# A changed work order, a simpler first head and no low parts on VectorE in the first dense unit

## The chip, the cores and the metric

The kernel runs on one core of a Trainium2 chip. The metric is the device time of one execution in microseconds (us). TensorE multiplies, VectorE, ScalarE and GpSimd do elementwise work, SyncE issues most of the DMAs. In the rows the engines are called PE (TensorE; PEld is its weight load), DVE (VectorE), ACT (ScalarE), POOL (GpSimd) and SP (SyncE); a name with a q, as SPq, is the queue of that engine.

## The reference

```python
# attention, 16 heads (2 x 8) of 768 x 64
mask = q_bucket[:, :, :, None] == k_bucket[:, :, None, :]   # buckets: 6 sign bits of q @ proj and k @ proj
scores = np.where(mask, scale * q @ k.T, -1e9)
attn = exp(scores - max) / (sum + 1e-9)
x = (attn @ v) as 1536 x 512
# four experts, hidden 1024
x = sum_e p[:, e] * (relu(x @ w1[e]) @ w2[e])
# dense layer, hidden 2048
h = x @ w_in
g = where(h >= 1, h, where(h <= -1, 0, (h + 1) ** 2 / 4))
out = g @ w_out
```

## The kernel before

Every large product is made from high and low parts: a 32-bit operand is rounded to a high part by ScalarE, and another engine subtracts it from the original, which gives the low part. Three products of parts (high x high, high x low, low x high) are added in PSUM.

The first stage is the attention, 96 steps of 128 query rows, six steps to a head. A step goes through the engines as follows: TensorE makes scores (L833, L836; two halves of 384 columns, first q x k, then q x k with the mask rows), VectorE finds the row maximum (L1064, `find_max`), ScalarE exponentiates (L1243), GpSimd normalises (L1416), TensorE turns blocks of the result (L848, `turn`), ScalarE and VectorE split the turned blocks (L1254, L1073), and TensorE multiplies with v (L861, `attend`). A score step waits until the scores two steps before have been exponentiated, since there are two sets of score banks. The order of each engine in this stage comes from a table, `LAGS`: each piece of work has a due time in steps, `attention_order()` sorts all pieces by it into `ORDER`, and every engine walks `ORDER` and takes its own pieces. The first unit of the expert stage (`product`, `combine`, `high_hidden`, `low_hidden`, and the preparation of its weights and of x) is planned into the end of the same list.

The mask of a head needs its sign bits. `project` multiplies q and k by proj (L801), `mask_bits` on VectorE compares (L1053), and `mask_rows` scales the bits into the mask operand: on VectorE for heads 0 and 1 (L886), on GpSimd later (L1399). For the heads from 2 on, k and q are loaded into one tile (`load_qk`), split by ScalarE (`high_qk`, L1236) and by GpSimd (`scale_k` L1389, `low_qk` L1394), and the parts are moved by DMA to their places (`move_high`, `move_low`). Heads 0 and 1 are prepared without moves. For head 0 the halves of k and q are loaded twice, to partitions 0 to 63 (`TOP`) and 64 to 127 (`BOTTOM`), by eight DMAs (L615, L617, L1199); SyncE issues six of them, ScalarE two, and GpSimd issues those of proj and flips. ScalarE makes the high parts over all 128 partitions at once, VectorE the low ones, and the second half of q comes as a piece of its own (`first_queries`). The projection of head 0 is in three pieces, so that the first k x q products of two score steps (`early_score`, L808) run ahead of the mask bits of the second half of q. The mask rows come in two halves. Head 1 is loaded twice as well, by four DMAs (L638), and VectorE's three pieces for it (`second_low`, L1033, L1036, L1041) stand among the first `find_max` pieces. Early on SyncE also issues the loads of heads 2 and 3, of identity, and of the experts' probabilities; GpSimd's first work is the sum of these (`sum_experts`, L1376 to L1381).

Behind the attention come 16 units, eight of experts (the first one planned in as said) and eight dense ones. A unit has 84 matmuls of seven products (L730) for each of two pairs, with VectorE combining them in PSUM (L940), and then the second product (L769). ScalarE takes the hidden tiles to high parts. In a dense unit ScalarE makes relu and square (L1177, L1179), VectorE limits (L952), ScalarE makes the high part (L1184), and GpSimd the low part (L1333, `low_g`) in the order of tiles. GpSimd also makes the low parts of the unit's weights (L1307, and L1328 for `w2`) and, in expert units, adds the gated result (L1343). Only in unit 8, the first dense one, does VectorE make the low parts of the first two hidden tiles (`early_low_g`, L956), placed by `split_hidden` behind its limiting of the tiles 1 and 2. VectorE's `combine(8, 1, U2)` stands in that unit behind all the limiting of pair 0. The second product of a unit starts on TensorE (`second(s, 0, 0)`) only once the low parts of the four tiles of pair 0 are done.

## Time and profile before

| | |
|---|---|
| median of 3 runs | 1001.74 us (999.13 to 1002.03) |
| profiled execution | 1002.49 us |
| its span in the trace | 1000.7 us |
| TensorE busy | 979.8 us (98%) |
| VectorE busy | 715.6 us (72%) |
| ScalarE busy | 561.4 us (56%) |
| GpSimd busy | 757.9 us (76%) |

The span is what the trace shows, from the first to the last instruction; 1.8 us of the profiled execution's time lie around it. A busy share is an average over stages that differ: the attention takes about the first quarter of the span, the expert units the next half, the dense units the last quarter.

### The profile page before, as it was taken

What the parts mean: (1) busy time and instruction counts of PE and PEld (TensorE: products, weight loads), DVE (VectorE), ACT (ScalarE), POOL (GpSimd) and SP (SyncE); (2) the same over time, 40 slices, a digit from 0 to 9 for tenths busy, and PEclk for the clock granted to TensorE, in tenths of its full rate; (3) what the DMA queues carried; (4) which work ended last, traced back from release to release, by engine and by line L of the source; (5) the groups of instructions that cost most, each with busy time, mean ns of one, the idle gap of its engine ahead of it and who ended that gap; (6) DMA issues with size and microseconds to landing.
All of it is one profiled execution on the core that took longest, in us unless ns stands there. A gap on an engine that the chain in (4) does not pass through costs nothing.

```text
span 1000.7 us, 16795 instructions
## 1 busy us (share of the span) xinstructions
PE 979.8 (98%) x5600; PEld 946.3 (95%) x5600; DVE 715.6 (72%) x1185; ACT 561.4 (56%) x1268; POOL 757.9 (76%) x839
## 2 busy tenths in 40 slices
PE   5999999999999999999999999999998999999998
PEld 4999999998999999999999999999997998899987
DVE  6999999998665556656766555666678567876664
ACT  5899999997243332434424333243446655876653
POOL 5799899995257866679865787667988778897773
PEclk8999999999999999999999999999999999999999
DMA  6645565410422112220242211222112212122131
GB/s 158 156 121 130 140 166 130 120 48 1 148 85 84 43 43 85 84 85 30 63 141 85 85 45 41 84 86 84 40 46 84 75 52 72 56 85 85 43 105 64
DMA packets 41446, 84.57 MB, mean 85 GB/s; under 512 B 4113, under 2 KB 6801, under 8 KB 41361
## 3 DMA queue, kind: packets, MB, share of 16 engines
q1 hardware_dynamic: 41104, 83.29, 27.7%
q8 instruction: 46, 0.75, 0.3%
q14 instruction: 40, 0.32, 0.1%
q10 hardware_dynamic: 160, 0.20, 0.1%
q0 software_dynamic: 96, 0.00, 0.0%
HBM read 63.79 MB, written 3.17 MB: 67 GB/s over the span
## 4 chain that ended last, share of the span: by engine, by line
PE 83%; POOL 9%; issue 3%; DVE 2%; DMA 1%; SPq 1%; ACT 1%; POOLq 0%; ACTq 0%; DVEq 0%
PE psum L769 40%; PE psum L730 34%; POOL probs L1416 3%; PE psum L861 3%; PE psum L848 3%; POOL kq_raw L1394 2%; PE psum L833 1%; PE psum L836 1%; PE psum L801 1%; POOL kq_raw L1389 1%; POOL w_lo L1307 1%; DVE probsT_lo L1073 0%; DMA p_raw<-in_domain_probs 0%; POOL km_ops L1399 0%; POOL v_ops L1404 0%
## 5 line engine op out<-in xcount | busy, mean ns | idle before, releaser
L730 PE MATMUL psum<-x_parts,w_hi 128*128 128x384 f32 x1344 | 341.8, 335 | 3.7 <-DVE u L940 3.7
L730 PEld LDWEIGHTS psum<-x_parts,w_hi 128*128 128x128 f32 x1344 | 242.9, 188 | 4.6 <-issue 4.0
L730 PE MATMUL psum<-x_parts,w_lo 128*128 128x384 f32 x672 | 224.9, 335 | 0.0
L1307 POOL TENSOR_TENSOR w_lo<-w_sums,w_hi 128x256 fp32r<-128x256 f32 x192 | 149.2, 783 | 61.9 <-ACT w_hi L1131 61.9
L1307 POOL TENSOR_TENSOR w_lo<-w_raw,w_hi 128x256 fp32r<-128x256 f32 x144 | 117.2, 814 | 95.8 <-ACT w_hi L1131 95.7
L769 PE MATMUL psum<-h_hi,w_hi 128*128 128x384 f32 x512 | 171.0, 334 | 0.0
L769 PE MATMUL psum<-h_lo,w_hi 128*128 128x384 f32 x512 | 171.0, 334 | 0.0
L769 PE MATMUL psum<-h_hi,w_lo 128*128 128x384 f32 x512 | 171.0, 334 | 0.0
L1159 ACT ACTIVATE a_b<-psum 128x384 f32<-128x384 f32 x48 | 23.4, 487 | 203.0 <-PE psum L730 203.0
L987 DVE TENSOR_TENSOR gated_tmp<-psum,gate 128x384 f32<-128x384 f32 x112 | 62.1, 556 | 92.5 <-PE psum L769 77.5
L1328 POOL TENSOR_TENSOR w_lo<-w_raw,w_hi 128x512 fp32r<-128x512 f32 x96 | 122.0, 1311 | 7.0 <-ACT w_hi L1139 7.0
L730 PEld LDWEIGHTS psum<-x_parts,w_lo 128*128 128x128 f32 x672 | 126.3, 188 | 0.0
L1343 POOL TENSOR_TENSOR x<-x,gated_tmp 128x384 f32<-128x384 f32 x112 | 118.4, 1061 | 2.7 <-DVE gated_tmp L987 2.7
L1168 ACT ACTIVATE h_hi<-psum 128x384 fp32r<-128x384 f32 x128 | 62.5, 490 | 95.8 <-DVE psum L940 95.8
L1131 ACT ACTIVATE w_hi<-w_sums 128x256 fp32r<-128x256 f32 x192 | 75.1, 405 | 66.5 <-issue 64.4
L1073 DVE TENSOR_TENSOR probsT_lo<-psum,probsT_hi 128x512 fp32r<-128x512 f32 x144 | 96.0, 683 | 10.6 <-ACT probsT_hi L1254 9.5
L1416 POOL TENSOR_SCALAR probs<-probs,row_weight,row_even 128x768 f32<-128x768 f32 x96 | 95.4, 1004 | 3.7 <-DVE row_weight L1069 2.0
L769 PEld LDWEIGHTS psum<-h_hi,w_hi 128*128 128x128 f32 x512 | 96.1, 188 | 0.0
L769 PEld LDWEIGHTS psum<-h_lo,w_hi 128*128 128x128 f32 x512 | 96.1, 188 | 0.0
L769 PEld LDWEIGHTS psum<-h_hi,w_lo 128*128 128x128 f32 x512 | 96.1, 188 | 0.0
L1064 DVE TENSOR_REDUCE row_negmax<-psum 128x1 f32<-128x770 f32 x96 | 91.0, 948 | 2.6 <-PE psum L836 2.3
L1254 ACT ACTIVATE probsT_hi<-psum 128x512 fp32r<-128x512 f32 x144 | 83.3, 598 | 16.1 <-PE psum L848 10.4
(110 smaller groups left out, 2011.9 us busy)
## 6 DMA issues: line engine op xcount, KB each, us to landing
w_raw<-in_w SPq DMA_DIRECT2D x30, 1024.0 KB, 5.1
w_raw<-in_w_in SPq DMA_DIRECT2D x8, 1024.0 KB, 5.2
w_raw<-in_w_out SPq DMA_DIRECT2D x8, 1024.0 KB, 5.3
v_raw<-in_v SPq DMA_DIRECT2D x16, 192.0 KB, 2.4
gate<-gate_dram SPq DMA_DIRECT2D x2, 1536.0 KB, 7.2
out<-x SPq DMA_DIRECT2D x12, 256.0 KB, 4.1
kq_raw<-in_kT SPq DMA_DIRECT2D x13, 192.0 KB, 3.1
kq_raw<-in_qT SPq DMA_DIRECT2D x13, 192.0 KB, 3.4
```

What stands on the lines that cost most here:

```text
L730: done = e.matmul(psum[:, bank, 0:HALF], left, right, start=t == 0 and n == 0, stop=t == HK - 1 and n == 2)
L769: done = e.matmul(psum[:, bank, 0:HALF if expert else BANK], left, right, start=pair == 0 and n == 0 and i == 0, stop=pair == 1 and n == 1 ...
L987: e.tensor_tensor(gated_tmp[:, at % GATED_TMP, :], ps, gate_view(s, half), ALU.mult).then_inc(gated, 1)
L1064: e.tensor_reduce(row_negmax[:, i:i + 1], psum[:, bank:bank + 2, 0:HALF + 1], AXES.XY, ALU.max, negate=True).then_inc(negmax_done, 1)
L1073: e.tensor_tensor(turned_view(u, probsT_lo), turn_psum(("turn", key)), turned_view(u, probsT_hi).bitcast(F32), ALU.subtract).then_inc(turn ...
L1131: e.activation(w1_hi[:, m, k, :, :], a_raw(m, k), ACT.Copy).then_inc(w1_high_done, 1)
L1168: e.activation(hidden_view(h_hi, m, n), tile_bank(s, m, n), ACT.Relu).then_inc(hidden_high, 1)
L1254: e.activation(turned_view(u, probsT_hi), turn_psum(("turn", key)), ACT.Copy).then_inc(turned_high, 1)
L1307: e.tensor_tensor(w1_lo[:, m, k, :, :], a_raw(m, k), w1_hi[:, m, k, :, :].bitcast(F32), ALU.subtract).then_inc(w1_low_done, 1)
L1328: e.tensor_tensor(w2_lo[:, t, :], w2_raw[:, t, :], w2_hi[:, t, :].bitcast(F32), ALU.subtract).then_inc(w2_low_done, 1)
L1343: e.tensor_tensor(piece, piece, gated_tmp[:, at % GATED_TMP, :], ALU.add).then_inc(acc_added, 1)
L1416: e.tensor_scalar(probs[:, i % PROBS, :], probs[:, i % PROBS, :], row_weight[:, i:i + 1], row_even[:, i:i + 1], ALU.mult, ALU.add).then_in ...
```

## The change

Three things are changed.

1. Unit 8 is treated as every other dense unit: GpSimd makes all low parts (`low_by_vector` and `early_low_g` are gone), and VectorE's `combine(8, 1, U2)` moves ahead of its limiting of the last tile.
2. k and q of heads 0 and 1 are loaded once, to `TOP`; the parts that live in `BOTTOM` are made from there. SyncE issues the DMAs of proj and flips among the first ones, GpSimd none. `early_score`, `first_queries`, the third projection piece and the half of the mask rows are gone: head 0 is projected in two pieces of four matmuls, its mask rows are one operation of 768 columns, and then the scores follow. VectorE's preparation of proj stands inside `first_operands`, behind the k parts of the first half.
3. The table `LAGS` has other values for most stages. For the start this gives VectorE the order first_operands 0 and 1, second_low 0, mask_bits 00 and 01, mask_rows 0, second_low 1 and 2, find_max 0 and 1, invert_experts, find_max 2; GpSimd the order scale_k 2, low_qk 2, sum_experts, scale_k 3, low_qk 3, normalise_experts, find_unmatched 0, normalise 0; ScalarE has high_qk 2 and 3 ahead of the first exponentiate. TensorE's order is that of before from score 5 to turn 136, VectorE's nearly so; ScalarE's and GpSimd's have many small swaps, as split_weights or a high_turned by a place or two. At the end low_x 4 moves on VectorE ahead of find_max 94, and the first product of unit 0 ahead of turn 137.

```diff
-        "first_head": [-5.69, -5.54, -5.39, -5.24, -5.19, -0.99, -0.89],
-        "second_load": -5.89,
-        "second_high": [-3.82, -3.62, -1.98],
-        "second_low": [1.84, 1.9, 1.95],
+        "first_head": [-4.63, -4.53, -4.43, -4.33, -4.23],
+        "second_load": -5.44,
+        "second_high": [-3.61, -3.41, -2.92],
+        "second_low": [-4.56, -4.08, -3.98],
...
             for half in range(2):
-                for rows in (TOP, BOTTOM):
-                    e.dma_start(first_raw[rows, 1, columns(half)], kT[0][:, columns(half)]).then_inc(first_k_loaded[half], 16)
-            for rows in (TOP, BOTTOM):
-                e.dma_start(first_raw[rows, 0, columns(1)], qT[0][:, columns(1)]).then_inc(first_q_loaded[1], 16)
+                e.dma_start(first_raw[TOP, 1, columns(half)], kT[0][:, columns(half)]).then_inc(first_k_loaded[half], 16)
+                if half == 0:
+                    for rows in (TOP, BOTTOM):
+                        e.dma_start(proj_raw[rows, :], proj).then_inc(proj_loaded, 16)
+            e.dma_start(flips[:], flip).then_inc(flips_loaded, 16)
...
-                        for rows in (TOP, BOTTOM):
-                            e.dma_start(second_raw[n][rows, :], src[1]).then_inc(loaded, 16)
+                        e.dma_start(second_raw[n][TOP, :], src[1]).then_inc(loaded, 16)
...
-                elif stage == "early_score":
-
-                    i = key[0]
-                    for half in range(2):
-                        e.matmul(psum[:, score_bank(i) + half, 0:HALF], q_ops[:, 0, P * i:P * i + P], k_ops[:, 0, columns(half)],
-                                 start=True, stop=False)
...
-            def early_low_g(s, n):
-                e.wait_ge(g_high, tile_count(s, 0, n))
-                e.tensor_tensor(hidden_view(h_lo, 0, n), g_tmp[:, (tile_count(s, 0, n) - 1) % G_TMP, :],
-                                hidden_view(h_hi, 0, n).bitcast(F32), ALU.subtract).then_inc(early_g_low, 1)
...
                     if n > 0:
                         limit(s, m, n - 1)
-                    if m == 0 and n >= 2 and low_by_vector(s):
-                        early_low_g(s, n - 2)
-                    if m == 0 and n == 3 and not low_by_vector(s):
-
-                        combine(s, 1, U2)
                     if n == 3:
+                        if m == 0:
+
+                            combine(s, 1, U2)
                         limit(s, m, n)
...
                         if kind == "ffn":
-                            for n in range(0 if m else low_by_vector(s), 4):
+                            for n in range(4):
                                 low_g(s, m, n)
```

## Rows read from the trace of the kernel before

**Rows 1.** Table by stage: stretch, busy us of each engine (count), granted clock, DMA share, GB/s.

```profile
28.50:230.00 201.50, 200.38 (x1326) 193.62 (x1325) 192.15 (x304) 190.28 (x411) 183.74 (x210) 1.00 0.46 121
...
744.40:780.90 36.50, 32.78 (x159) 29.38 (x158) 26.05 (x36) 20.88 (x49) 32.39 (x38) 0.95 0.18 58
```

**Rows 2.** Chain that ended last, in order of time: start us, us, what.

```profile
763.58 17.30 PE psum L769 x72
780.88 14.58 PE psum L730 x84
795.47 16.36 PE psum L769 x72
```

**Rows 3.** Timeline of VectorE at unit 8: start us, us, engine, line, operation.

```profile
752.76 5.27 DVE L956 TENSOR_TENSOR h_lo<-g_tmp,h_hi 128x384 fp32r<-128x384 f32 x1
757.96 0.54 DVE L952 SCALAR_TENSOR_TENSOR g_tmp<-psum,g_tmp 128x384 f32<-128x384 f32 x1
```

**Rows 4.** Timeline of GpSimd at unit 8; in brackets the idle time before, and its releaser.

```profile
752.27 0.79 POOL L1307 TENSOR_TENSOR w_lo<-w_raw,w_hi 128x256 fp32r<-128x256 f32 x1
...
755.07 2.55 POOL L1328 TENSOR_TENSOR w_lo<-w_raw,w_hi 128x512 fp32r<-128x512 f32 x2
759.13 1.96 POOL L1333 TENSOR_TENSOR h_lo<-g_tmp,h_hi 128x384 fp32r<-128x384 f32 x2 [1.52 <-ACT h_hi L1184]
```

**Rows 5.** Timeline of TensorE at unit 8.

```profile
756.58 0.34 PE L730 MATMUL psum<-x_parts,w_lo 128*128 128x384 f32 x1
760.64 0.59 PE L730 MATMUL psum<-x_parts,w_hi 128*128 128x384 f32 x2 [3.72 <-DVE u L940]
```

**Rows 6.** Table by stretch as in group 1: behind gaps of TensorE, the last around one.

```profile
762.00:765.50 3.50, 3.50 (x11) 3.02 (x10) 2.48 (x5) 3.30 (x8) 2.77 (x4) 0.51 0.19 33
14.70:21.30 6.60, 6.60 (x21) 6.42 (x22) 4.63 (x8) 4.02 (x9) 6.05 (x12) 0.50 0.38 93
24.80:28.30 3.50, 3.36 (x16) 2.88 (x14) 2.09 (x4) 2.91 (x7) 3.34 (x5) 0.51 1.06 251
...
232.00:236.00 4.00, 2.32 (x18) 2.03 (x17) 4.00 (x6) 3.51 (x9) 3.84 (x4) 1.00 0.00 0
```

**Rows 7.** Timeline of the first 26 us, several engines.

```profile
5.20 0.18 DVE L1008 CAST proj_ops<-proj_raw 128x24 fp32r<-128x24 f32 x1 [3.80 <-DMA proj_raw<-in_proj]
...
6.55 0.94 PE L801 MATMUL psum<-k_ops,proj_ops 128*108 128x384 f32 x2 [6.55 <-DVE k_ops L1019]
...
11.65 0.96 DVE L1064 TENSOR_REDUCE row_negmax<-psum 128x1 f32<-128x770 f32 x1
...
13.66 0.88 ACT L1243 ACTIVATE probs<-psum,row_negmax 128x768 f32<-128x768 f32 x1
...
14.69 1.01 PE L833 MATMUL psum<-k_ops,q_ops 128*128 128x384 f32 x2 [2.84 <-ACT probs L1243]
...
14.96 0.95 DVE L1041 TENSOR_TENSOR q_ops<-w_raw,q_ops 64x768 fp32r<-64x768 f32 x1
...
17.06 1.96 POOL L1394 TENSOR_TENSOR kq_raw<-kq_raw,kq_hi 128x384 f32<-128x384 f32 x2
...
22.48 1.05 DVE L886 TENSOR_SCALAR km_ops<-qm_ops 12x768 fp32r<-12x768 f32 x1
...
23.10 3.21 POOL L1416 TENSOR_SCALAR probs<-probs,row_weight,row_even 128x768 f32<-128x768 f32 x3
...
23.62 0.59 PE L833 MATMUL psum<-k_ops,q_ops 128*128 128x384 f32 x2 [1.42 <-DVE km_ops L886]
```

**Rows 8.** DMAs of the first 30 us: median us from issue to landing.

```profile
w_raw<-in_kT SPq DMA_DIRECT2D x3, 192.0 KB, 3.6
```

**Rows 9.** Timeline at the attention's end: VectorE, and what TensorE waits for.

```profile
232.33 2.08 DVE L910 TENSOR_TENSOR x_parts<-w_sums,x_parts 128x768 fp32r<-128x768 f32 x1
...
235.16 0.63 PE L848 MATMUL psum<-ident,probs 128*128 128x128 f32 x4 [1.68 <-DVE probsT_lo L1073]
...
240.01 0.95 DVE L910 TENSOR_TENSOR x_parts<-w_raw,x_parts 128x768 fp32r<-128x768 f32 x1
```

More of the change, by code:

```diff
@@ L56, in build @@
         "score": [0, 0, 0, 0, 0, 0],
[L57 to L65 removed]
+        "find_max": [0.36, 0.86, 0.35, 0.14, 0.43, 0.14],
@@ L66, in build @@
+        "exponentiate": [1.33, 0.95, 1.21, 1.06, 1.21, 1.21],
+        "normalise": [4.46, 3.46, 3.27, 3.78, 3.47, 2.88],
+        "find_unmatched": [4.23, 3.2],
+        "add_epsilon": [4.0, 3.91],
+        "invert": [4.26, 3.74],
+        "turn": [6.3, 6.17, 6.04, 6.3, 6.3, 5.98, 6.75, 6.17, 5.98],
+        "high_turned": [6.58, 6.69, 6.3, 6.51, 6.69, 6.35, 6.83, 6.42, 6.02],
+        "low_turned": [6.97, 7.22, 6.63, 6.97, 6.9, 6.79, 6.61, 6.9, 6.72],
         "attend": [10.83, 11.42, 11.7, 10.79, 10.99, 12.13],
-        "copy_lowpart": [12.24, 12.64],
+        "copy_lowpart": [12.24, 12.4],
@@ L157, in attention_order @@
         at(-10.7, "first_operands", 1)
-        at(-10.6, "first_queries")
-        for n, time in enumerate(LAGS["early_score"]):
-            at(time, "early_score", n)
         at(LAGS["second_load"], "second_load")
@@ L747, in second @@
                     e.wait_ge(w2_low_done, MT * s + MT // HK * (pair + 1))
-                wait_hidden(s, pair, 3 if half or pair == 0 else 2)
+                e.wait_ge(hidden_low if expert else g_low, tile_count(s, pair, 3 if half or pair == 0 else 2))
                 if pair == 0 and s == 0 and g == 0:
@@ L783, in tensor_program @@
                     ps = turn_psum((stage, key))
-                    terms = [(k_ops, 0), (k_ops, 1), (q_ops, 0), (q_ops, 1)]
-                    if h == 0:
-                        terms = terms[(0, 0, 2)[half]:(4, 2, 4)[half]]
-                    for n, (ops, part) in enumerate(terms):
-                        first = 0 if ops is q_ops else PC - SIDE
-                        if h == 0 and ops is k_ops and part == 0:
+                    for n, (ops, part) in enumerate(((q_ops, 0), (q_ops, 1), (k_ops, 0), (k_ops, 1))):
+                        first = 0 if n < 2 else PC - SIDE
+                        if (h, n) == (0, 2):
@@ L800, in tensor_program @@
                             e.wait_ge(second_k_low, 1)
[L801 to L802 removed]
+                        made = e.matmul(ps[0:D + PC, 0:HALF], proj_ops[:, part, first:first + D + PC], ops[:, h % OPS, columns(half)],
+                                        start=n == 0, stop=n == 3)
                     made.then_inc(projected, 1)
[L804 to L809 removed]
@@ L831, in tensor_program @@
                     for half in range(2):
-                        if key[0] >= len(LAGS["early_score"]):
-                            e.matmul(psum[:, bank + half, 0:HALF], q_ops[:, slot, rows], k_ops[:, slot, columns(half)],
-                                     start=True, stop=False)
+                        e.matmul(psum[:, bank + half, 0:HALF], q_ops[:, slot, rows], k_ops[:, slot, columns(half)], start=True, stop=False)
                     for half in range(2):
@@ L1089, in vector_program @@
                     for m in range(PAIRS):
-                        if m == 0 or kind == "expert" or low_by_vector(s):
+                        if m == 0 or kind == "expert":
                             combine(s, m, U2)
@@ L1196, in split_hidden @@
                         high_g(s, m, n)
-            for rows in (TOP, BOTTOM):
-                e.dma_start(first_raw[rows, 0, columns(0)], qT[0][:, columns(0)]).then_inc(first_q_loaded[0], 16)
+            for half in range(2):
+                e.dma_start(first_raw[TOP, 0, columns(half)], qT[0][:, columns(half)]).then_inc(first_q_loaded[half], 16)
             for stage, key in ORDER:
@@ L1366, in done @@
                     return x_low_made(0, *key)
-            for rows in (TOP, BOTTOM):
-                e.dma_start(proj_raw[rows, :], proj).then_inc(proj_loaded, 16)
-            e.dma_start(flips[:], flip).then_inc(flips_loaded, 16)
             for stage, key in ORDER:
```

201 lines of the change are left out of this document (78 added, 123 removed).

## The prediction

> **What bounds the kernel.** I read the table by stage first, then the chain that ended last, then the timelines of the three places that the change touches. TensorE is busy for 200.4 of 201.5 us between 28.5 and 230 us, and VectorE, ScalarE and GpSimd for 192, 190 and 184 us of it [rows 1]. So the attention, once it is full, runs at TensorE's pace with three engines just behind it: what reaches TensorE late at its start or end costs its full length, and in the middle a new order can lose but hardly gain (1.1 us of gaps are all there is). In the expert and dense units the chain is TensorE alone, 14.58 us for the 84 matmuls of the products and 16.36 us for the second product of an undisturbed dense unit [rows 2]. The step into the dense units is the exception: between 744.4 and 780.9 us TensorE is busy for 32.8 of 36.5 us, at a clock of 0.95 [rows 1].
>
> **The step into the dense units.** Here the reader is to see one VectorE instruction. The first low part, L956 on 128 x 384, took 5.27 us, while the limiting operation of the same size behind it, with one input in PSUM, took 0.54 [rows 3]. GpSimd was in an unbroken stream from before 752.27 to 755.07 + 2.55 = 757.62, and VectorE's next operation starts at 757.96 [rows 3, 4]: VectorE stood until the stream ended. Behind L956 waited three limiting operations and the combines that TensorE's product A22 needs, so TensorE stopped at 756.92 and went on at 760.64, after 3.72 us [rows 5]. Then it ran at the lower of its two levels (clock 0.51 from 762.0 to 765.5), which costs half of 3.5, 1.75 us [rows 6]. The sum can be checked from the chain: the products without a gap would end at 780.88 - 16.36 - 5.5 = 759.0, counted forward as 744.4 + 14.58 = 759.0; the second product ended at 780.88 where 759.0 + 16.36 = 775.4 was possible, 5.5 us late [rows 2].
>
> The Trainium skill, SBUF — State Buffer, section "Who interferes with whom", says that a VectorE instruction with two SBUF inputs and a GpSimd instruction that reads SBUF exclude each other, and that whoever comes first holds the ports for its whole instruction. The kind of block agrees with L956. By the rule as it stands VectorE would have come in behind one GpSimd operation, within about 1 us; the row shows it held behind at least five, and the row decides.
>
> Without early_low_g VectorE issues nothing with two SBUF inputs here. Its limiting and combines follow ScalarE as in later dense units, where this order costs TensorE nothing, so A22 doesn't wait and TensorE reaches the second product at 759.0. In its place comes a new wait: that product needs all four low parts of pair 0, which now are GpSimd's, behind w2's first two low parts. GpSimd is free at 757.62 and makes one in 1.96 / 2 = 0.98 us [rows 4]: 757.62 + 4 x 0.98 = 761.54. TensorE idles for 2.5 us instead of 3.7. For the clock I have gaps on both sides: 2.84 us at 14.69 [rows 7] was followed by 0.50, 1.42 us at 23.62 [rows 7] by 0.51, but 1.68 us at 235.16 [rows 9] by none, 1.00 [rows 6]. 2.5 us is nearest to 2.84, and I take the drop, again 1.75 us. New lateness 2.5 + 1.75 = 4.3, gain 5.5 - 4.3 = **1.2 us**. If the clock holds, the lateness is 2.5 and some tenths more: TensorE then comes to the second half of the product at 761.5 + 4 x 1.36 = 767.0 (1.36 = 16.36 / 12, six matmuls), and the third low part of pair 1 is ready at 761.54 + 2.55 + 3 x 0.98 = 767.0, or 0.5 later if VectorE's weight sums get in between. The gain would be 2.5 to 3.0. GpSimd has two operations of 0.98 us more here; unit 9's weights, its next work, are due only when the second product ends, some 14 us later.
>
> **The start.** Fewer bytes are loaded, but the first projection waited for VectorE's preparations, which began when proj landed at 5.20 [rows 7]; proj's second DMA is issued third by SyncE instead of second by GpSimd, at the same time within tenths. The new order does the first k parts ahead of that, and then, one after the other, proj's parts, two q parts, one more pair of k parts and second_low 0: about 3 us, to 8.2. Its load is a risk: SyncE issues it behind five DMAs (by my count at about 3.9), and with 3.6 us to landing [rows 8] it is there at 7.5, just in time. The mask bits of the second half end at about 9.75, the mask rows (0.7 to 1.05, [rows 7]) at 10.5 to 10.8. Then the two other pieces of second_low at 0.95 each [rows 7] stand ahead of find_max 0, which was at 11.65 before and is now at 12.4 to 12.7, 0.96 long [rows 7]. Exponentiate 0 would start at 13.4 to 13.7; before it started at 13.66, since ScalarE's high_qk 2 stood ahead [rows 7]. So the loss of early_score and the two moved pieces cost nothing by themselves: score 2 comes at 14.4 to 14.7 (14.69 before).
>
> But GpSimd idled at first, as its opening work waited for the last small load; it now begins, at some 10.5 by the loads, with scale_k 2 (a kind and size of L1416, 3.21 / 3 = 1.07 us) and low_qk 2 (1.96 us) [rows 7], on top of VectorE's second_low 1 and 2, which have two SBUF inputs. Bounds: nothing, if VectorE wins each time, and 1.07 + 1.96 = 3.0 us if it stands through the whole stream. I take 0.6. Against it, GpSimd has head 2 and head 3 done earlier: its stretch up to normalise 0 (at 23.10, [rows 7]) starts 2 to 3 us earlier, normalise 0 comes at 20.6 to 21.5, and turn 1 no longer waits for it. It needs two normalised steps, which were there at 23.10 + 2 x 1.07 = 25.2, while TensorE had from 23.62 on only score 6 and turn 0, some 1.1 us of work: 0.5 us. The gap of 1.42 us before score 6 stays at 0.9 to 1.4, as mask_rows 1 follows the same projection. Start: +0.6 - 0.5 - 0.3 = **-0.2 us**, bounds -2.2 (all that GpSimd is surely ahead) and +2.5.
>
> **Middle and end of the attention.** TensorE's order is unchanged, 1.1 us of gaps can't be halved much, and ScalarE's many swaps can each delay a piece by one operation (an exponentiate is 0.88, [rows 7]), once or several times: bounds 0 and +2.5, taken **+0.4**, nearest to the gaps of before. At the end, L910 took 2.08 us beside GpSimd's x_lo and 0.95 alone, and TensorE lost 1.68 us behind it [rows 9]. The change moves it one find_max earlier, where GpSimd is still busy: it can be as long again, now ahead of find_max 94, with a product to fill TensorE a little sooner. Bounds -1.7 and +1.5, taken **0**.
>
> **The sum** against the profiled execution (1002.49 us, span 1000.7): -1.2 - 0.2 + 0.4 = -1.0, so 1001.5. That execution was 0.75 above the median of the runs, 1001.74; set against the median, the forecast is 1000.7.
>
> **Rivals.**
> 1. The clock doesn't drop at the new gap of 2.5 us. For it the 1.68 us gap at 235.16 without a drop; against it the one of 1.42 with one. Gain at the step 2.7 instead of 1.2: 999.2.
> 2. The head start of GpSimd passes through. For it: GpSimd itself is busy for 184 of 201.5 us [rows 1], so work done ahead there may be what the middle lacks, and 2.2 us are more than any other term. Against it: TensorE's own work is what fills the stretch. With the step 1.2: 1001.74 - 1.2 - 2.2 + 0.2 = 998.5; with rival 1 as well, 997.0.
> 3. Slower: at the start GpSimd's stream holds VectorE's second_low 1 and 2 as it held L956. The place is 10.5 to 14.5 us; the price is up to 3.0 us before find_max 0, and then find_max 2 stands behind invert_experts, which waits for GpSimd's sums: one more operation's length, some 0.5 us. From 2 us on it eats up the gain at the step, and with a loss in the middle of 2 us the kernel is slower: -1.2 + 3.5 + 1.7 = +4.0, 1005.7. By the skill's rule of one whole instruction each, in a sentence that the sum doesn't need, VectorE would lose at most some 2 us here.
> 4. The low parts on GpSimd bound unit 8 longer than reckoned, if one of the four has to let a VectorE operation pass or the stream ends later: +1 us on the forecast, 1001.7, no change at all. Inside the range.
>
> **Chances.** The forecast, with the drop and small terms elsewhere, 0.5; rival 1 0.17; rival 2 0.15; rival 3 0.1; rival 4 0.08. A difference of 0.3%, 3.0 us, is about what a measurement of this kernel can tell from none. Faster by more (below 998.7): most of rival 2 and a part of rival 1, 0.22. Slower by more: rival 3, and the tails of the middle, 0.12. Within: 0.66. The range that leaves out 2 in 10 is 997.3 to 1003.8.
>
> **What would show it.** No 5 us instruction on VectorE at unit 8; a gap of TensorE of 2.5 us directly ahead of L769, ended by GpSimd's low part, and then a clock of 0.5 or 1.00; unit 8 ending 14.58 + 16.36 + 2.5 or + 4.3 us after its start. At the start: exponentiate 0 near 13.7 (late: rival 3, with VectorE's second_low over 1 us each), normalise 0 near 21. Unit 8's start against 744.4 [rows 1] tells what the attention lost or won, as nothing between them changes; if it is off by more than 2.5 us, a swap in the middle, which I haven't traced piece by piece, is the reason and the prediction is wrong there.

## The result, and the profile after

| | before | changed |
|---|---|---|
| median | 1001.46 us (999.13 to 1002.59, 6 runs) | 996.16 us (995.09 to 998.51, 6 runs) |
| profiled execution, its span | 1002.49, 1000.7 us | 998.51, 996.7 us |

The ratio is 0.995, with a 95% interval from 0.9937 to 0.9964: 5.0 us faster (3.6 to 6.3). The forecast was 1000.7 us, in a range from 997.3 to 1003.8, so the time lies below the range. The profiled execution is the slowest of the six; the step-by-step accounts below therefore use means over the profiles of many kernels that share a part.

The page, its line on busy time; VectorE, ScalarE and GpSimd have as much work as before, TensorE too:

```profile
PE 979.3 (98%) x5600; PEld 945.5 (95%) x5600; DVE 711.7 (71%) x1181; ACT 561.1 (56%) x1268; POOL 757.6 (76%) x838
```

The table by stage, with the columns of [rows 1]; the first two rows answer to those of before:

```profile
28.50:228.49 199.99, 198.82 (x1315) 192.16 (x1313) 190.73 (x300) 188.77 (x408) 184.04 (x208) 1.00 0.47 123
...
741.40:776.80 35.40, 32.74 (x159) 29.24 (x158) 22.74 (x34) 20.65 (x49) 33.07 (x40) 0.95 0.19 60
...
758.00:762.00 4.00, 3.24 (x8) 2.62 (x9) 2.24 (x5) 3.72 (x9) 4.00 (x5) 0.57 0.02 4
...
24.50:28.50 4.00, 3.79 (x24) 3.06 (x22) 3.40 (x7) 3.84 (x10) 3.42 (x4) 1.00 0.47 137
```

Unit 8 is reached at 741.4 us for 744.3, and takes 35.4 us for 36.5. Behind the new gap the clock is 0.57, as it was 0.51 behind the old one [rows 6]. The last row is a stretch where before ran at the lower level [rows 6] and the changed kernel doesn't.

The chain at unit 8, the changed kernel (start us, us, what); [rows 2] are those of before:

```profile
748.76 3.50 POOL w_lo L1236 x5
752.25 2.51 POOL w_lo L1257 x2
754.76 3.86 POOL h_lo L1262 x4
758.76 18.01 PE psum L737 x72
776.77 14.58 PE psum L706 x84
791.36 16.36 PE psum L737 x72
```

GpSimd's stream runs without a break through the unit's weights, the two first low parts of w2 and the four low parts of pair 0, and releases TensorE. The second product takes 18.01 us where an undisturbed one takes 16.36: that is the clock. The timelines of the same place, three engines:

```profile
752.20 2.57 POOL L1257 TENSOR_TENSOR w_lo<-w_raw,w_hi 128x512 fp32r<-128x512 f32 x2
...
752.35 0.56 DVE L899 SCALAR_TENSOR_TENSOR g_tmp<-psum,g_tmp 128x384 f32<-128x384 f32 x1 [0.48 <-ACT g_tmp L1108]
...
754.60 1.06 DVE L887 TENSOR_TENSOR psum<-psum,u 128x384 f32<-128x384 f32 x2
...
754.70 3.91 POOL L1262 TENSOR_TENSOR h_lo<-g_tmp,h_hi 128x384 fp32r<-128x384 f32 x4
...
758.76 0.76 PE L737 MATMUL psum<-w_hi,h_hi 128*128 128x512 f32 x1 [2.66 <-POOL h_lo L1262]
```

VectorE has no 5 us instruction any more (5.27 us in [rows 3]); TensorE's gap has moved from the product [rows 5] to the second product, 2.66 us for 3.72, and GpSimd's low part ends it. The start, several engines; [rows 7] has before's, except for GpSimd's first work there, which is

```profile
13.47 0.20 POOL L1376 TENSOR_TENSOR p_sum<-p_raw 128x12 f32<-128x12 f32 x1 [10.38 <-DMA p_raw<-in_domain_probs]
```

The changed kernel:

```profile
4.58 0.18 DVE L962 CAST proj_ops<-proj_raw 128x24 fp32r<-128x24 f32 x1 [0.36 <-DMA proj_raw<-in_proj]
...
5.71 0.94 PE L765 MATMUL psum<-q_ops,proj_ops 128*108 128x384 f32 x2 [5.71 <-DVE q_ops L839]
...
10.70 0.90 POOL L1315 TENSOR_SCALAR kq_raw<-kq_raw,kq_scale 128x768 f32<-128x768 f32 x1 [10.28 <-ACT kq_hi L1165]
...
10.78 1.63 DVE L980 TENSOR_TENSOR q_ops<-w_raw,q_ops 64x768 fp32r<-64x768 f32 x1
...
13.43 0.90 ACT L1172 ACTIVATE probs<-psum,row_negmax 128x768 f32<-128x768 f32 x1 [0.75 <-DVE row_negmax L1000]
...
14.48 1.01 PE L786 MATMUL psum<-k_ops,q_ops 128*128 128x384 f32 x2 [1.73 <-ACT probs L1172]
...
19.67 2.92 POOL L1342 TENSOR_SCALAR probs<-probs,row_weight,row_even 128x768 f32<-128x768 f32 x3 [0.34 <-DVE row_weight L1005]
...
23.05 0.62 PE L786 MATMUL psum<-k_ops,q_ops 128*128 128x384 f32 x2 [1.11 <-DVE km_ops L994]
```

proj is there 0.6 us earlier, the first projection starts 0.84 us earlier, GpSimd's first work of this stage begins at 10.70 instead of 13.47 and normalises at 19.67 instead of 23.10. The end of the attention:

```profile
226.03 1.83 POOL L1252 TENSOR_TENSOR x_parts<-x,x_parts 128x768 fp32r<-128x768 f32 x1
...
226.99 0.41 PE L813 MATMUL psum<-probsT_hi,v_ops 128*128 128x384 f32 x1 [0.48 <-DVE x L1015]
...
227.48 1.19 DVE L857 TENSOR_TENSOR x_parts<-w_sums,x_parts 128x768 fp32r<-128x768 f32 x1
```

VectorE's piece of x takes 1.19 us for 2.08, since GpSimd's (226.03 + 1.83 = 227.86) is nearly over when it starts; the gap of 1.68 us [rows 9] is gone.

### The profile page after: what moved, and what is told of

The parts are those of the page before. It is cut to its first block, busy times and chain, and to the rows that moved or that the text cites. A ratio compares the mean times of both kernels' runs of the same rounds, so it can differ in the third digit from the quotient of the medians.

```text
span 996.7 us, 16777 instructions
## 1 busy us (share of the span) xinstructions
PE 979.3 (98%) x5600; PEld 945.5 (95%) x5600; DVE 711.7 (71%) x1181; ACT 561.1 (56%) x1268; POOL 757.6 (76%) x838
## 4 chain that ended last, share of the span: by engine, by line
PE 93%; DVE 2%; POOL 2%; ACT 2%; issue 1%; DMA 0%; SPq 0%; ACTq 0%; POOLq 0%
PE psum L737 40%; PE psum L706 34%; PE psum L813 6%; PE psum L800 5%; PE psum L786 3%; PE psum L788 3%; PE psum L765 2%; ACT probs L1172 1%; POOL w_lo L1236 0%; DVE row_negmax L1000 0%; ACT probsT_hi L1183 0%; DVE probsT_lo L1009 0%; POOL h_lo L1262 0%; POOL x L1272 0%; DMA proj_raw<-in_proj 0%
## 5 line engine op out<-in xcount | busy, mean ns | idle before, releaser
L737 PE MATMUL psum<-h_hi,w_hi 128*128 128x384 f32 x512 | 171.0, 334 | 0.0
L737 PE MATMUL psum<-h_lo,w_hi 128*128 128x384 f32 x512 | 171.0, 334 | 0.0
L737 PE MATMUL psum<-h_hi,w_lo 128*128 128x384 f32 x512 | 171.0, 334 | 0.0
L737 PEld LDWEIGHTS psum<-h_hi,w_hi 128*128 128x128 f32 x512 | 96.1, 188 | 0.0
L737 PEld LDWEIGHTS psum<-h_lo,w_hi 128*128 128x128 f32 x512 | 96.1, 188 | 0.0
L737 PEld LDWEIGHTS psum<-h_hi,w_lo 128*128 128x128 f32 x512 | 96.1, 188 | 0.0
```

Of the source, the lines that this page charges most:

```text
L737: done = e.matmul(psum[:, bank, 0:HALF if expert else BANK], left, right, start=pair == 0 and n == 0 and i == 0, stop=pair == 1 and n == 1 ...
```

## The experiments

Every ratio below is against the kernel before, measured beside it. "Start" is the time at which exponentiate 12 begins (pieces are counted from 0), "middle" from there to exponentiate 84, "end" from there to the first second product of unit 0, "unit 8" from its first product to that of unit 9, all in the profile of the kernel named. Before has 39.84, 167.04, 52.76 and 36.44 us; the changed kernel 38.33, 166.63, 51.78 and 35.23. From unit 0's second product to unit 8 every profile has 484.6 us, and from unit 9's start to the end 219.9 to 220.3.

### The step into the dense units

**b_step**: of the change only the low parts.

```diff
-        return 2 if s == EXPERT_UNITS else 0
+        return 0
```

> The kernel before with one edit: GpSimd makes all low parts of unit 8. Theory A (the step is worth its own 1.2 us and the rest came from the attention): unit 8 starts at 744.4 as before, TensorE idles 2.5 to 2.7 us ahead of L769, unit 8 ends about 1.2 us earlier (clock 0.5 behind the gap) or about 2.9 (clock 1.00); the time falls by 1.2 to 2.9 us, ratio 0.997 to 0.999. Rival: the step made all 5 us, by moving the clock or the transfers behind it: ratio 0.995.

0.998 (0.9971 to 0.9989), 2.0 us. Unit 8 takes 33.78 us: the 2.59 us gap ahead of the second product wasn't followed by the lower clock in this profile.

**a_vector_low**: the changed kernel with VectorE's low parts of unit 8 put back (`early_low_g` and its waits).

> The changed kernel with its first part undone: VectorE makes two low parts of unit 8 again. Theory A (the step is worth 1.1 us with equal clocks, up to 2.7 where only the old form meets the drop): unit 8 takes 36.4 us to the start of unit 9 if the clock drops and 34.9 if not, against 35.2 or 33.8 in the changed kernel; the time goes up by 1.1 to 2.7 us on the changed kernel, ratio to before 0.996 to 0.998. Rival: the gain of the parts depends on each other, and without this one nothing is left of the rest: ratio 0.999 to 1.000.

0.9965 (0.9953 to 0.9977): 1.5 us lost against the changed kernel (-0.3 to 3.3, from the two intervals). Both directions together give the step 1.5 to 2.0 us.

**b_psum_low**: the kernel before, with one of the two inputs of L956 in PSUM.

```diff
-                e.tensor_tensor(hidden_view(h_lo, 0, n), g_tmp[:, (tile_count(s, 0, n) - 1) % G_TMP, :],
-                                hidden_view(h_hi, 0, n).bitcast(F32), ALU.subtract).then_inc(early_g_low, 1)
+                e.scalar_tensor_tensor(out=hidden_view(h_lo, 0, n), in0=tile_bank(s, 0, n), scalar=0.0,
+                                       in1=hidden_view(h_hi, 0, n).bitcast(F32), op0=ALU.max, op1=ALU.subtract).then_inc(early_g_low, 1)
```

> The kernel before with VectorE's two low parts of unit 8 reading the tile in PSUM instead of its limited copy in SBUF, so that one of their two inputs is in SBUF and not both; the low parts of these two tiles are then those of values that are not limited, a part of the computation that is changed. Theory, an operation of VectorE with both inputs in SBUF can't run beside GpSimd's unbroken stream: the two pieces take 0.55 us each instead of 5.27 us, the gap ahead of the second product falls from 3.7 us to 2.8 us or less, ratio 0.998 as with the low parts taken from VectorE. Rival, VectorE waits for something else in these 5 us (its place in the queue, a semaphore that the trace puts inside the operation): the long instruction stays, ratio 1.0.

0.996 (0.9947 to 0.9972), 4.0 us, twice what was expected. Its timeline at unit 8:

```profile
750.32 0.73 POOL L1307 TENSOR_TENSOR w_lo<-w_raw,w_hi 128x256 fp32r<-128x256 f32 x1
...
750.79 0.55 DVE L956 SCALAR_TENSOR_TENSOR h_lo<-psum,h_hi 128x384 fp32r<-128x384 f32 x1
...
751.01 0.73 POOL L1307 TENSOR_TENSOR w_lo<-w_sums,w_hi 128x256 fp32r<-128x256 f32 x1
...
751.94 0.55 DVE L956 SCALAR_TENSOR_TENSOR h_lo<-psum,h_hi 128x384 fp32r<-128x384 f32 x1
...
755.58 1.98 POOL L1333 TENSOR_TENSOR h_lo<-g_tmp,h_hi 128x384 fp32r<-128x384 f32 x2
...
757.71 0.47 PE L769 MATMUL psum<-w_hi,h_hi 128*128 128x512 f32 x1 [0.34 <-POOL h_lo L1333]
```

The instruction takes 0.55 us beside the same stream of GpSimd: what held it for 5.27 us was its second input in SBUF. The form of the instruction changed as well, but in before the second L956, still a TENSOR_TENSOR, took 0.54 us at 758.42 us, where GpSimd stood idle. The Trainium skill, SBUF — State Buffer, section "Who interferes with whom", says that a VectorE instruction with at most one SBUF input (outside the two-port modes) doesn't contend with GpSimd; the 0.55 us agree. And since VectorE then does take two pieces off GpSimd, the gap is 0.34 us and unit 8 takes 31.86 us. This is a test of time alone: the high part is subtracted from the tile as it is before its limiting, so the low parts of these two tiles aren't the right ones. The idea of the part that the change removes failed by where its operand lay; no kernel here has both the right values and one input in PSUM.

**b_fill** and **a_fill** put idle matmuls into gaps, to see what the lower clock costs: seven ahead of score 6 in before, fourteen ahead of the second product of unit 8 in the changed kernel.

```diff
+                if s == EXPERT_UNITS:
+                    e.wait_ge(w2_low_done, MT * s + 1)
+                    e.wait_ge(g_low, 1)
+                    for n in range(14):
+                        e.matmul(psum[:, 0, 0:HALF], h_hi[0][:, 0, 0:P], w2_hi[:, 0, 0:HALF], start=True, stop=True)
                 for g in range(4):
                     second(s, g, 0)
```

> The kernel before with seven extra matmuls, 1.2 us, in TensorE's gap ahead of score 6 (22.2 to 23.6 us). Their result is not used. Theory A (the start's gain in the changed kernel is the drop of the clock at 24.8 to 28.3 us that no longer came): the clock stays at 1.00 there and exponentiate 9 and all later ones come about 1.5 us earlier, ratio about 0.9985. Rival B (the start's gain comes from GpSimd's head start): the clock stays up but exponentiate 12 and later move by less than 0.4 us.

> The changed kernel with 14 extra matmuls between the two products of unit 8, in TensorE's gap of 2.66 us. Their result is not used. If the drop of the clock behind the gap costs what I reckoned, the granted clock stays at 1.00 there, the second product (72 matmuls) takes 16.4 us instead of 18.0 and the kernel gains 1.6 us on the changed one: ratio to before about 0.993. Rival: with the clock up TensorE catches up with GpSimd's low parts of pair 1 and waits: gain under 0.6 us.

b_fill 0.9995 (0.9986 to 1.0004), a_fill 0.9945 (0.9932 to 0.9957). In a_fill the second product takes 16.45 us to unit 9 for 17.85, so where the clock drops it costs 1.4 us; the median of the runs moved by 0.9 us against the changed kernel and not by the 1.6 us expected, both within the intervals. In b_fill the clock stays up between 24.5 and 28.5 us, and exponentiate 12 comes at 38.55 us instead of 39.84, 1.3 us for the 1.5 expected, but the ratio says 0.5 us (-0.4 to 1.4): the profiled execution of before is one of its slower ones. b_step and b_psum_low have the same start without filling and don't show the drop either, and over the 111 executions of before beside these experiments the granted clock, as a mean over the execution, goes from 0.990 to 0.998, with 0.993 in the profiled one. The 34 at 0.993 or less took 1002.4 us on average, the 20 at 0.997 or more 1000.0. Of ten profiles with all low parts on GpSimd, a gap of 2.56 to 2.66 us and no filling, six show the drop and four don't (b_step, a_tail_back, a_sum_first and b_rest with 33.7 to 33.8 us for unit 8, the others with 35.2 to 36.7).

**a_defer**: the changed kernel, and GpSimd's last three additions of unit 7 behind unit 8's low parts.

```diff
+                    if s == EXPERT_UNITS:
+                        for g in range(EXPERT_GROUPS - GATED_TMP, EXPERT_GROUPS):
+                            add_group(s - 1, g)
                     if s + 1 in FIRST_OF_PASS:
```

> The changed kernel with GpSimd's last three additions of unit 7 moved behind its low parts of unit 8 (nobody needs them before unit 10). If GpSimd's queue sets the new gap of 2.66 us, the low parts of pair 0 are done 3.0 us earlier, the gap shrinks to under 0.3 us, the clock stays at 1.00 and unit 8 takes 31.0 to 31.3 us instead of 33.8 to 35.2: 2.6 to 4.0 us faster than the changed kernel, ratio to before 0.991 to 0.992. Rival: ScalarE's high parts or VectorE's limiting come next and TensorE still waits over 1 us: gain under 1.5 us.

0.9913 (0.9899 to 0.9926), 993.08 us: faster than both kernels. Its table by stage, around unit 8:

```profile
738.00:772.00 34.00, 34.00 (x175) 31.12 (x174) 25.31 (x36) 20.75 (x49) 31.67 (x38) 1.00 0.18 62
```

TensorE doesn't stop once. Unit 8 takes 30.9 us = 14.56 + 16.36, which is all that the step could give. This also shows the new bound to be GpSimd's stream, as the chain above says: three additions of 1.0 us moved away remove 2.66 us of gap and the drop.

### Middle and end of the attention

**b_tail** gives before the changed due times of sum_x, high_x, low_x, product, copy_first, combine and high_hidden; **a_tail_back** gives the changed kernel those of before.

```diff
-        "low_x": [89.87, 90.97, 93.44, 94.97, 95.77, 99.17, 99.57],
+        "low_x": [88.23, 89.26, 92.29, 93.39, 94.19, 97.28, 97.99],
...
-            98.21, 99.11, 99.21, 99.6, 100.7, 100.71, 102.14, 105.41, 105.61, 105.81, 106.01, 106.21, 106.41,
+            96.84, 98.76, 98.91, 99.41, 100.4, 100.41, 101.73, 105.11, 105.31, 105.51, 105.71, 105.91, 106.11,
```

> The kernel before with the changed kernel's due times of sum_x, high_x, low_x, product, copy_first, combine and high_hidden alone: the end of the attention. Theory A: VectorE's x_lo (L910) at 232 takes about 1.1 us instead of 2.08, TensorE's gap of 1.68 us goes, unit 0's second product starts at 258.7 instead of 259.8 and the rest is as before: -1.1 us. Rival: the order alone gives nothing, the 2.08 us were chance of where GpSimd stood: within 0.3 us.

> The changed kernel with the due times of the end of the attention (sum_x, high_x, low_x, product, copy_first, combine, high_hidden) as before. Theory A (the end's new order is worth 0.5 to 1.0 us behind exponentiate 84 and 0.4 us ahead of it): from exponentiate 84 to the first L737 it takes 52.7 us again instead of 51.6 to 51.8, from 12 to 84 167.0 instead of 166.6, and L857 on VectorE takes 2 us again; ratio to before 0.996. Rival: the end gained from the start's lead, not from its order: no loss, ratio 0.995.

b_tail 0.9999 (0.999 to 1.0008), end 52.20 us; a_tail_back 0.9984 (0.9971 to 0.9996), end 53.86 us. The same edit is worth nothing on one side and 3.4 us (1.6 to 5.2, from the two intervals) on the other. a_tail_back's timeline, GpSimd, VectorE and TensorE:

```profile
228.99 1.83 POOL L1252 TENSOR_TENSOR x_parts<-x,x_parts 128x768 fp32r<-128x768 f32 x1
...
229.57 2.07 DVE L857 TENSOR_TENSOR x_parts<-w_sums,x_parts 128x768 fp32r<-128x768 f32 x1
...
232.38 0.63 PE L800 MATMUL psum<-ident,probs 128*128 128x128 f32 x4 [1.67 <-DVE probsT_lo L1009]
...
247.89 0.41 PE L813 MATMUL psum<-probsT_hi,v_ops 128*128 128x384 f32 x1 [0.68 <-DVE x L1015]
```

The two pieces of x start 0.58 us apart (0.57 in before [rows 9], where GpSimd's starts at 231.76), VectorE's waits for GpSimd's, and TensorE for VectorE's low part of a turn. The second gap is 0.22 us long in before and in the changed kernel. 1.67 + 0.46 = 2.13 us is the difference in the end, 53.86 - 51.78 = 2.08. So the interaction is with the middle, and two kernels test that: **b_mid** has only the changed due times of the middle (find_max to split_second), **b_midtail** those and the tail's.

> The kernel before with the due times of the changed kernel for the middle of the attention alone (find_max, exponentiate, normalise, turns, splits, the weights of unit 0), its own start, its own end and its own unit 8. Theory A, the middle's swaps are worth nothing by themselves: ratio 0.9995 to 1.0005, the stretch from exponentiate 12 to 84 at 167.0 us as before, the 1.68 us gap ahead of a turn at the end as before. Theory B, the swaps carry what the low-parts-back kernel has over the end's own half microsecond (0.9965 less 0.0005): ratio 0.9975, and the stretch 12 to 84 is shorter by over 1 us.

> The kernel before with the changed kernel's due times for middle and end, its own first heads and its own unit 8. If middle and end simply add: ratio 0.999 to 0.9995, x_lo on VectorE near 1.0 to 1.2 us, no gap over 0.6 us ahead of a turn, 84 to the first second product near 52.2. If it is the two together that give the 3.5 us of the low-parts-back kernel: 0.9965 without any change to the first heads. If it takes the first heads' order as well: 0.9995 here, and the difference to 0.9965 belongs to the start.

b_mid 1.002 (1.001 to 1.0029), slower than before, its end 53.86 us; b_midtail 0.9999 (0.999 to 1.0007), its end 51.53. In the order of before the end's due times matter by 0.6 us; in the new order the old ones cost 1.1 and the new ones gain 1.2. The middle's own stretch is 166.4 to 166.8 us in 13 of 14 profiles with the new order, against 166.8 to 167.0 in four with before's start, middle and end; but b_tail, with the old order of the middle and the new end, has 166.57 too, so it isn't shown which of the due times shorten it. Which of the end's due times do it, four kernels tell. **a_x4_back** has the first of the added lines, **a_x34_back** the second:

```diff
-        "low_x": [88.23, 89.26, 92.29, 93.39, 94.19, 97.28, 97.99],
+        "low_x": [88.23, 89.26, 92.29, 93.39, 95.77, 97.28, 97.99],
+        "low_x": [88.23, 89.26, 92.29, 94.97, 95.77, 97.28, 97.99],
```

**a_x_back** puts back sum_x, high_x and low_x as a whole, **a_prod_back** the other four stages.

> The changed kernel with one due time put back, VectorE's x_lo piece 4 from 94.19 to 95.77, behind find_max 94. Theory C, the end's gain is that this piece no longer meets a GpSimd tensor_tensor: the piece takes some 2.1 us instead of 1.2, a gap of 1.2 to 1.7 us comes back ahead of a turn, the stretch from exponentiate 84 to the first second product grows by 1 to 2 us from 51.8, ratio 0.996 to 0.997. Rival, it is the other due times of the end (the first product ahead of turn 137) that gain: this kernel stays at 0.995.

> The changed kernel with two due times put back, low_x 3 on GpSimd from 93.39 to 94.97 and low_x 4 on VectorE from 94.19 to 95.77. In the changed kernel GpSimd's piece 3 (1.83 us) is over before VectorE's piece 4 has run for 0.4 us; in the kernel before they start 0.6 us apart. Theory, the end's loss is this meeting of two operations with both inputs in SBUF: VectorE's piece takes 2.0 to 2.1 us, a gap near 1.7 us ahead of a turn, the stretch from exponentiate 84 to the first second product at 53.0 to 53.9 us for 51.8, ratio 0.996 to 0.997. Rival, the first product's place ahead of turn 137 or the sums decide: 51.8 us, no gap, ratio 0.995.

> The changed kernel with the due times of all the work on x put back (sum_x, high_x, low_x; the first product stays ahead of turn 137). Theory, the gap of 1.7 us ahead of the turn needs VectorE's piece within 0.6 us behind the start of GpSimd's, which the whole set of x gives: the piece takes 2.1 us, the gap is there, the stretch from exponentiate 84 to the first second product is 53.5 to 53.9 us for 51.8, ratio 0.997. Rival, the products' places make it: 51.8 us, ratio 0.995.

> The other half of the end: the changed kernel with the due times of product, copy_first, combine and high_hidden put back, so that the first product stands behind turn 137, and the work on x left as changed. Theory as for its neighbour: the stretch stays at 51.8 to 52.2 us, the ratio at 0.995 to 0.9955. Rival, the products make the loss: a gap ahead of a turn or an attend comes back, 53.5 us, ratio 0.997.

a_x4_back 0.9956 (0.9944 to 0.9968), end 51.72 us, no gap: VectorE's piece starts at 230.02, long after GpSimd's. a_x34_back 0.9961 (0.9947 to 0.9975), end 51.81: the pieces meet, but 1.2 us apart, VectorE's takes 1.49 us and no turn waits. Both expectations of mine failed. In the other two the theory failed as well: a_x_back was to have the gap and 53.5 us or more, a_prod_back 51.8 to 52.2. a_x_back 0.9968 (0.9957 to 0.998), end 52.29: the piece takes 2.02 us and still no gap over 0.6 us is there, as TensorE has the first product to do ahead of the turn. a_prod_back 0.9966 (0.9952 to 0.9979), end 52.87, with the 0.68 us gap ahead of the attend. The two halves cost 0.5 + 1.1 = 1.6 us apart and 2.1 together. The gap ahead of the turn needs both: the pieces of x that meet, and nothing for TensorE to do meanwhile.

### The start

**s_only**: the changed first heads (loads, projection, no early_score), with before's due times elsewhere and VectorE's low parts. **b_rest** is its opposite: all of the change but the first heads.

> The kernel before with the new loading and order of the first two heads alone: VectorE's low parts of unit 8 and the old due times of the rest stay. Theory A (the start gains 0.8 us on the mean, as exponentiate 12 came at 37.6 to 38.3 us with it and at 38.0 to 39.8 without): exponentiate 12 at 37.6 to 38.4 us, all later stages as before, ratio 0.999. Rival 1 (GpSimd's head start passes through): 2 us, ratio 0.998. Rival 2 (the start is nothing, its two profiles were chance): 1.000.

> Everything of the changed kernel but its first heads: the kernel before with the due times of middle and end and without VectorE's low parts. If the terms add: the middle and end alone measured 0.9999, the step 0.998, so 0.998, and the difference to the whole change (0.995) is the start's, 3 us. If the start is worth only the 1.4 us of the profiles' means: 0.9965.

s_only 1.0005 (0.9992 to 1.0018), start 39.08 us, and its middle takes 167.87 us, 0.8 more than before's; b_rest 0.9981 (0.9972 to 0.999), start 39.67. By b_rest the first heads are worth the larger part of the gain, 3.1 us (1.5 to 4.7, 0.9981 less 0.995), by s_only nothing: beside the old due times they don't pay. **a_double** loads k and q of heads 0 and 1 twice again, **a_sum_first** puts `sum_experts` back to the head of GpSimd's work.

```diff
-                e.dma_start(first_raw[TOP, 1, columns(half)], kT[0][:, columns(half)]).then_inc(first_k_loaded[half], 16)
+                for rows in (TOP, BOTTOM):
+                    e.dma_start(first_raw[rows, 1, columns(half)], kT[0][:, columns(half)]).then_inc(first_k_loaded[half], 16)
...
-        for stage, time in zip(("sum_experts", "invert_experts", "normalise_experts"), LAGS["experts"]):
+        for stage, time in zip(("sum_experts", "invert_experts", "normalise_experts"), (-10.9, *LAGS["experts"][1:])):
```

> The changed kernel with k and q of heads 0 and 1 loaded twice again (six more DMAs, each also waited for), the order unchanged. In the profiles so far exponentiate 12 starts on average at 38.9 us with the start of the kernel before and at 37.4 us with the changed one. Theory, the start gains by its transfers: exponentiate 12 near 38.9 us again, ratio 0.9965. Rival, it gains by the order of the engines: exponentiate 12 within the 36.6 to 38.3 us seen, ratio 0.995.

> The changed kernel with sum_experts back at the head of GpSimd's work, as in the kernel before, so that scale_k 2, low_qk 2 and everything behind them on GpSimd start later. Theory, GpSimd's head start (normalise 0 at 19.7 us for 23.1 us) is what the start gains: exponentiate 12 near 38.9 us, ratio 0.9965. Rival, GpSimd catches up anyway and VectorE's and ScalarE's order decides: exponentiate 12 within 36.6 to 38.3 us, ratio 0.995.

a_double 0.9979 (0.9969 to 0.9988), 2.9 us lost against the changed kernel (1.3 to 4.6), start 39.34 us. a_sum_first 0.9975 (0.9964 to 0.9987), 2.5 us lost (0.7 to 4.3), start 38.44. Their timelines; a_double:

```profile
6.62 0.95 PE L767 MATMUL psum<-q_ops,proj_ops 128*108 128x384 f32 x2 [6.62 <-DVE q_ops L841]
...
13.04 0.93 ACT L1168 ACTIVATE kq_hi<-kq_raw,kq_scale 128x768 fp32r<-128x768 f32 x1 [1.08 <-DMA kq_raw<-in_qT]
...
14.08 0.90 POOL L1318 TENSOR_SCALAR kq_raw<-kq_raw,kq_scale 128x768 f32<-128x768 f32 x1 [13.65 <-ACT kq_hi L1168]
...
15.44 0.88 ACT L1175 ACTIVATE probs<-psum,row_negmax 128x768 f32<-128x768 f32 x1
```

and a_sum_first:

```profile
10.51 0.21 POOL L1302 TENSOR_TENSOR p_sum<-p_raw 128x12 f32<-128x12 f32 x1 [10.08 <-DMA p_raw<-in_domain_probs]
...
17.71 0.59 SPq L637 DMA_DIRECT2D v_raw<-in_v  x1
...
21.31 0.52 ACT L1196 ACTIVATE v_ops<-v_raw 128x384 fp32r<-128x384 f32 x1 [2.63 <-DMA v_raw<-in_v]
...
22.86 0.58 PE L786 MATMUL psum<-k_ops,q_ops 128*128 128x384 f32 x2 [3.05 <-ACT probs L1172]
...
24.71 0.99 PE L786 MATMUL psum<-k_ops,q_ops 128*128 128x384 f32 x2
```

With the double loads the first projection is 0.9 us later and head 2 reaches GpSimd 3.4 us later. ScalarE's high parts of heads 2 and 3 stand ahead of exponentiate 0 in the new order and wait for their loads, so exponentiate 0 begins at 15.44 us for 13.43 in the changed kernel and 13.66 in before. So a_double doesn't measure a gain of the single loads over before: it shows that the new order needs them.

With the sums first GpSimd is in time for its own next piece (normalise 0 begins at 19.30), so my reason for that kernel didn't hold. But its head start passes on by another way. Its low part of head 2 ends at 15.22 us for 14.22 in the changed kernel; SyncE issues the moves of these parts behind it, and behind them the load of v, at 17.71 for 16.71; ScalarE's high part of v waits 2.63 us for that load and begins at 21.31 for 20.17, and exponentiate 4 stands behind it. TensorE, ahead up to score 5, stops for 3.05 us. It starts again at the higher level (0.58 us for two matmuls) and falls to the lower within 2 us (0.99 us at 24.71). On that level hangs a good part of the start's differences. The table by stage for the same 4 us, b_midtail and b_step:

```profile
24.50:28.50 4.00, 4.00 (x18) 3.67 (x17) 1.95 (x5) 2.29 (x6) 3.84 (x6) 0.50 1.05 220
```

```profile
24.50:28.50 4.00, 3.90 (x26) 3.58 (x27) 3.18 (x5) 3.30 (x7) 3.84 (x6) 1.00 1.04 251
```

Of eight profiles with the old start, the five with a clock under 1.00 in this stretch (0.50 to 0.83: before, b_tail, b_mid, b_midtail, b_rest) reach exponentiate 12 at 39.39 us on average, the three without at 38.22. Of nine profiles with the new start, its own loads and its own order, none has it: 37.28 us (36.61 to 38.33). All three with the old start and the new middle have it, 39.50 us on average, and so has s_only, the new start with the old middle (0.71).

## Why the prediction was wrong

**The step (-1.2): the waits right, the clock taken as sure, short by some tenths.** The 5 us instruction went, the gap is 2.66 us for the 2.5 forecast, directly ahead of L737 and ended by GpSimd, the clock fell, and unit 8 takes 35.2 us where 14.58 + 16.36 + 4.3 = 35.2 was forecast. What I had as a choice between two worlds, drop or no drop (rival 1), differs from one profile to the next with the same gap: six of ten have it. The mean of unit 8 is 36.34 us in the seven profiles with VectorE's unchanged low parts (one of them b_fill, 34.91), and 34.86 in the ten, 1.5 us; b_step's ratio says 2.0 (1.1 to 2.9).

**The middle (+0.4): the loss didn't come.** ScalarE's swaps cost nothing that the profiles show; the stretch is some 0.3 us shorter.

**The end (0, bounds -1.7 and +1.5): taken wrong, inside its bounds.** I argued that a VectorE piece moved one find_max earlier would meet GpSimd's work as before. I hadn't followed GpSimd's own piece, whose due time moves too, from 94.97 to 93.39: it is over in time. And the product ahead of turn 137, which I mentioned as filling TensorE "a little", covers the wait even where the pieces meet (a_x_back). Before to changed: 52.76 to 51.78, 1.0 us; against the same middle with the old end 2.1.

**The start (-0.2, bounds -2.2 and +2.5): the term that failed.** Its single events were close: exponentiate 0 at 13.43 for 13.4 to 13.7, GpSimd's beginning at 10.70 for 10.5, score 2 at 14.48 for 14.4 to 14.7, VectorE's second_low 2 stretched to 1.63 us by GpSimd (+0.7 for the +0.6 taken), normalise 0 at 19.67 for 20.6 to 21.5. The sum was still wrong, and behind these events. proj landed 0.6 us earlier than I had it and the first projection began 0.84 us earlier, but little of that came through: between the five profiles with before's start and middle and the nine with the changed start, the mean of exponentiate 0 goes from 13.18 to 12.95 us, of exponentiate 4 from 21.47 to 20.92, of exponentiate 6 from 25.82 to 24.44 and of exponentiate 12 from 38.62 to 37.28. Of the 1.3 us, 0.8 are won between exponentiate 4 and 6. This is where I had put the wait of turn 1 for GpSimd's normalised steps, at 0.5 us. b_step shows the wait with the old start and the clock up:

```profile
23.68 0.63 PE L848 MATMUL psum<-ident,probs 128*128 128x128 f32 x4 [0.86 <-issue]
24.60 0.66 PE L848 MATMUL psum<-ident,probs 128*128 128x128 f32 x4 [0.29 <-POOL probs L1416]
```

And I saw the low clock behind before's gap at score 6 [rows 6] but gave its disappearance no value. Against the three old-start profiles without it (38.22) the start is 0.9 us shorter; the other 0.4 are its share in the five. By b_rest's ratio the first heads are worth 3.1 us (1.5 to 4.7), which has in it what the new middle costs beside the old start (0.9 us, below). That is rival 2 in effect (998.5, chance 0.15), though the time came out lower still; for its mechanism a_sum_first shows one way on which GpSimd's head start passes through, by SyncE's queue and the load of v.

Why proj landed earlier: from issue to landing it took 3.1 us in before, on GpSimd's queue, 2.6 in the changed kernel and 2.7 in a_double, both on SyncE's. With the double loads back it takes 0.1 us of the 0.5 more, so the bytes are the small part; whether the queue makes the rest wasn't tried by itself. In a_double proj is also issued 0.6 us later, behind one more DMA.

**The sum.** By the means of profiles -1.5 - 0.3 - 1.0 - 1.3 = -4.1 us, with -5.0 (-6.3 to -3.6) measured, and -1.0 forecast. Rival 3 didn't happen: second_low 1 took 0.95 us and second_low 2 1.63, not 3 us together beyond their own. The stated reserve, that an error of more than 2.5 us at unit 8's start would be "a swap in the middle", named the wrong place: unit 8 came 3.0 us earlier (741.4 for 744.4), from start and end. One reading was wrong without harm: ahead of TensorE's product stood two limiting operations and the second low part, not three limiting operations.

**What stays open.** How the clock at 24.5 us is decided: the gaps ahead of it are 1.4 us in before and 1.5 in b_mid with the drop, 1.25 and 0.86 in b_step and 1.9 in a_tail_back and a_double without. a_sum_first loses 2.5 us by its ratio but 1.2 by its profile's start. b_midtail's ratio (0.9999, so -1.0 to +0.7 us) is less than its profile's middle and end alone would give, -1.6; the new middle with the old start costs 39.50 - 38.62 = 0.9 us in the profiles' means (38.62 is that of the five with the old start and the old middle), which leaves -0.7. The granted clocks of all executions point the same way: on average 0.9941, 0.9930 and 0.9943 in b_mid, b_midtail and b_rest, against 0.9948 in before and 0.9949 to 0.9968 in the four others with the old start and the old middle. No kernel was made to test that the clock is the reason.

## What to carry to other kernels

An instruction of VectorE with both inputs in SBUF, placed beside an unbroken stream of GpSimd, can cost the stream's rest (5.27 us here) and not its own length: look at what GpSimd does in that time, give it one input in PSUM where that can be (0.55 us in b_psum_low), or move GpSimd's less urgent work (a_defer, 3 us). Due times are tuned to one another, so undo and add parts in both contexts before a part is called worthless: the end's was worth 0 in one and 2 to 3 us in the other. Where a gap of TensorE may or may not be followed by the lower clock, price it as a chance, and compare starts over several profiles, as a single profile's start lay up to 1 us from the mean of its kind.

## What was not expected of the hardware

**The hold lasted for the stream.** L956 was held behind at least five GpSimd instructions in a row; at the start and the end of the attention pieces of the same kind got in behind one (2.07 us beside a single GpSimd piece of 1.83, 1.63 us at 10.78). Both are seen; what decides between them isn't shown.

**The clock at the start differs between executions.** TensorE's pairs of 384 columns follow each other every 0.64 us at the lower level and every 0.35 us at the higher. The first go over to 0.35 at 17.2 us in b_step and at 21.2 us in before, which have the same start. The Trainium skill, TensorE: Matmul & The Clock Gate, section "Part 1: The HAM clock gate", says that the number of slow matmuls at a kernel's start varies from run to run of one kernel; these profiles agree. The table's clock column can miss it: it says 1.00 for the changed kernel between 14 and 20 us, where its pairs follow at 0.64 us:

```profile
14.00:20.00 6.00, 5.52 (x17) 5.39 (x18) 3.15 (x6) 3.49 (x9) 5.14 (x14) 1.00 0.69 164
```

There the spacing of the matmuls is the better witness. So the mean clock of an execution, too, is compared above only between kernels with the same start.
